# VectorE's attention work and accumulator read placed ahead of the gate's low part

## The chip, the core and the metric

The kernel runs on one core of one Trainium2 chip. The metric is device microseconds. TensorE does the matmuls, VectorE (DVE), ScalarE (ACT) and GpSimd (POOL) the elementwise work, and SyncE (SP) issues the DMAs. Each engine runs its own instructions strictly in the order in which they are written, and the engines meet at semaphores.

## The reference

A linear attention with a decaying state over 4 batches, 8 heads, 768 positions and 48 channels, then two MLPs (384 to 2048 to 384) over the 3072 tokens:

```python
for t in range(S):
    kt, vt, rt, wt = (k[:, :, t], v[:, :, t], r[:, :, t], w[:, :, t])
    cur = np.einsum('bhd,bhe->bhde', u[None] * kt, vt)
    y[:, :, t] = np.einsum('bhd,bhde->bhe', rt, state + cur)
    state = wt[:, :, :, None] * state + np.einsum('bhd,bhe->bhde', kt, vt)
# first MLP
h = x @ w_in
g = np.where(h >= 1, h, np.where(h <= -1, 0.0, (h + 1) ** 2 / 4))
x = g @ w_out
# second MLP
h = x @ w_in
g = h * (1.0 / (1.0 + np.exp(-1.702 * h)))
return g @ w_out
```

## The kernel before

The attention is cut into 24 chunks of 128 positions (6 for each batch). A chunk passes through stages: a scan of its decays on VectorE (`suffixes`, L691), decayed keys on GpSimd (`keys`, L464), a second scan and the decayed queries on VectorE (`queries`, L704 and L712), products on GpSimd (L475, L478, L484), transposed keys on TensorE (L906) that ScalarE copies to `k_nat` (`natural_keys`, L586), scores on TensorE (L927), masked by VectorE (`scores`, L727, twice), the diagonal term (L913 and L914 on TensorE, L719 on VectorE), the finish on TensorE (L942, L948, L958), the result on VectorE (`result`, L737), its high half on ScalarE (`result_hi`, L595) and low half on VectorE (`result_lo`, L743), and the next chunk's state on VectorE (`next_state`, L757 and L760, or L754 alone in the first chunk of a batch). TensorE's scores of a chunk wait for the state of the chunk before it and for `k_nat`.

The MLPs run in 18 tiles: the first MLP takes ten tiles of 1, 1, 2, 2, 3, 3, 3, 3, 3, 3 chunks, the second eight tiles of three. A tile has 16 steps (`FS`), one for each 128 of the 2048 hidden channels, so there are 288 steps. Tiles 0 and 1 (`raw`) use plain fp32 matmuls. From tile 2 on each product is made of three passes over operands that are split in a high and a low part: 9 matmuls for the up projection of a step and 9 for its down projection.

A step s goes round the engines. TensorE makes h (`up`, L976). ScalarE applies the first part of the activation (L619 and L621, or the sigmoid on L624). VectorE finishes it (`gate`, L789 or L793) into `act_r`. ScalarE writes the high part `g_hi` (`high_part`, L602), VectorE the low part `g_lo` (`low_part`, L799: `act_r` minus `g_hi`). TensorE's down projection of the step (L1001) waits for the low part and adds to `acc_ps`. TensorE's order is up(s), attention work due at s, down(s-2). So down(s) comes behind up(s+2). Up(s) waits for the gate of step s-2, which frees its bank of PSUM. At step 2 of each tile ScalarE (L610) and VectorE (`read_acc`, L805) copy the accumulators of the tile before it.

The attention work is laid into the steps by hand: `FINISH[c]` is the step in which chunk c is finished on TensorE, from 5 to 8 steps apart in tiles 1 to 3 and 5 or 6 steps apart after that, and each engine has a table `due` of what it does at which step: on VectorE the queries of the next chunk at FINISH, the result one step after FINISH, the low half of x and the state two steps after it, the scan of the next chunk's decays at 56% of the way between two finishes, scores and diagonal at 75%. The last chunk finishes at step 139. VectorE writes its order in one loop over the steps: low part of s-1, accumulator read, attention work, gate of s, and then slices of the low half of the weights (`split_lo`, L767) in steps 32 to 42 and 148 to 163. GpSimd writes the other slices (L455).

Of the kernel before, what the change touches and what calls it, by code (L numbers as in the profile page):

```python
# [21 lines left out]
FS = FF // P  # L22
# [32 lines left out]
def main_tiles():  # L55
    tiles, first = [], 0
    for n in FIRST_SIZES:
        tiles.append(Tile(len(tiles), 0, first, n, len(tiles) < RAW_TILES, True))
        first += n
    for t in range(TILES):  # L60
        tiles.append(Tile(len(tiles), 1, t * CPT, CPT, False, False))
    return tiles


def plain_tiles():
    return [Tile(t, t // TILES, t % TILES * CPT, CPT, False, False) for t in range(2 * TILES)]
# [34 lines left out]
def wait(engine, sem, value):  # L101

    if value <= 0:
        return
    engine.wait_ge(sem, value)


def build(nc, rkw_in, v_in, u_in, weights_in, out):
# [3 lines left out]
    with ExitStack() as ctx:  # L112
# [66 lines left out]
        def program(chunked):  # L179
            tiles = main_tiles() if chunked else plain_tiles()  # L180
            last1 = max(t.index for t in tiles if t.mlp == 0)
            raws = sum(t.raw for t in tiles)
# [9 lines left out]
            def split(s):  # L192

                return s - raws * FS
# [97 lines left out]
            def part_r(b):  # L292
                return rkw[b][:, 0:NT]
# [4 lines left out]
            def part_w(b):  # L298
                return rkw[b][:, 2 * NT:2 * NT + SCAN].rearrange("p (j c) -> p j c", c=CW)

            def pairs(ap):
                return ap.rearrange("p (j c) -> p j c", j=NJ)
# [19 lines left out]
            def wait_inputs(engine, c):  # L322
                wait(engine, rkw_loaded[c % 2], (c // 2 + 1) * 16)
# [6 lines left out]
            with nc.Block() as block:  # L330
# [348 lines left out]
                def _(dve):  # L679
# [19 lines left out]
                    def queries(c):  # L699

                        b = c % 2
                        wait(dve, seed_done, c + 1)
                        wait(dve, r_dec_done, c)
                        nc.vector.tensor_tensor_scan(prod[:, :, :].rearrange("p j c -> p (j c)"),  # L704
                                                     part_w(b).rearrange("p j c -> p (j c)"),
                                                     seed[:, :, :].rearrange("p j c -> p (j c)"),
                                                     0.0, ALU.mult, ALU.add).then_inc(prod_done, 1)
                        wait(dve, prod_done, c + 1)
                        wait_inputs(dve, c)
                        wait(dve, y_done, c - 1)  # L710
                        wait(dve, aa_done, c - 1)
                        nc.vector.tensor_tensor(pairs(r_dec[b][:, :]), pairs(part_r(b)), prod[:, :, 0:C],  # L712
                                                ALU.mult).then_inc(r_dec_done, 1)
# [62 lines left out]
                    def gate(s, t, f):  # L776
                        h = h_ps[f % 2][:, 0:t.width]
                        if t.mlp == 0:
                            wait(dve, square_done, s + 1)
                            if t.raw:  # L780
                                wait(dve, down_done, s - 5)
                                to = g_raw[:, raw_place(s), :]
                            else:
                                if t.index == raws and f < 2:
                                    wait(dve, down_done, t.step(0) - 4 + 2 * f)
                                wait(dve, g_lo_done, split(s) - 1)
                                wait(dve, g_hi_done, split(s) - 1)
                                to = act_r[:, f % 2, 0:t.width]
                            nc.vector.scalar_tensor_tensor(to, act_c[:, f % 2, 0:t.width], 1.0, h, ALU.min, ALU.max  # L789
                                                           ).then_inc(h_free, 1)  # L790
                        else:
                            wait(dve, sigmoid_done, s - (last1 + 1) * FS + 1)
                            nc.vector.tensor_tensor(act_r[:, f % 2, :], h, act_r[:, f % 2, :], ALU.mult).then_inc(h_free, 1)  # L793

                    def low_part(s, t, f):

                        wait(dve, g_hi_done, split(s) + 1)
                        wait(dve, down_done, s - WR + 1)
                        nc.vector.tensor_tensor(g_lo[:, f % WR, 0:t.width], act_r[:, f % 2, 0:t.width],  # L799
                                                g_hi[:, f % WR, 0:t.width].bitcast(F32), ALU.subtract).then_inc(g_lo_done, 1)  # L800
# [57 lines left out]
                    for t in tiles:  # L858
                        for f in range(FS):
                            s = t.step(f)  # L860
                            if f > 0 and not t.raw:
                                low_part(s - 1, t, f - 1)
                            elif t.index > raws:
                                low_part(s - 1, tiles[t.index - 1], FS - 1)
                            if f == 2 and t.index > 0:
                                read_acc(tiles[t.index - 1])
                            if chunked:
                                for stage, c in due.get(s, ()):
                                    if stage == "result":
                                        result(c)  # L870
                                    elif stage == "result_lo":
                                        result_lo(c)
                                    elif stage == "state":
                                        next_state(c)
                                    elif stage == "suffix":
                                        suffixes(c)
                                    elif stage == "scores":
                                        scores(c)
                                    elif stage == "diagonal":
                                        diagonal(c)  # L880
                                    elif stage == "queries":
                                        queries(c)
                            gate(s, t, f)
                            for n in lo_slots.get(s, ()):
                                if n in on_dve:
                                    split_lo(n)
                            if chunked and t.index == last1 + 1 and f == 4:
                                reduce_flag()
                            if chunked and t.index == last1 + 1 and f == 8:
                                set_flag()  # L890
                            if f == 6 and t.index + 1 in loads:
                                split_x_lo(tiles[t.index + 1])
# [355 lines left out]
```

## Time and profile before

| | |
|---|---|
| median of 3 runs | 975.43 us (973.14 to 977.09) |
| the profiled execution | 972.71 us, span 968.9 us |
| TensorE busy | 932.4 us (96%) |
| VectorE busy | 512.2 us (53%), 848 instructions |
| ScalarE busy | 453.9 us (47%) |
| GpSimd busy | 189.5 us (20%) |

The page's chain of work that ended last lies on TensorE for 87% of the span, 37% on the up projection (L976) and 37% on the down projection (L1001). The line of granted clock shows 9 in all of the 40 slices, but it is a mean for each slice; a short stretch at half clock is seen only in a finer cut. The times in all rows are microseconds from the start of the span, unless a row says that they are nanoseconds.

### The profile page before, as it was taken

Reading aid. Unit: us, or ns where it says so; the run is one execution under the profiler, and the core shown is the slowest. Engines: PE = TensorE matmul, PEld = TensorE weight load, DVE = VectorE, ACT = ScalarE, POOL = GpSimd, SP = SyncE. Lnnn points to the kernel's source line nnn. Section 1 sums busy time; section 2 is a strip of 40 time slices with the busy share of each in tenths; the row PEclk is TensorE's granted clock in tenths of the full one; section 3 lists DMA queues with packets and bytes.
Section 4 is the critical chain, followed back from the end, with each engine's and each line's share of the span. In section 5 each row is a group of like instructions: output and inputs, shape, how many; then the busy total and the mean of one; then the engine's idle time right before and its main releaser. Section 6 shows DMA issues by size and latency. Waiting matters only on the chain.

```text
span 968.9 us, 17206 instructions
## 1 busy us (share of the span) xinstructions
PE 932.4 (96%) x6530; PEld 906.9 (94%) x6530; DVE 512.2 (53%) x848; ACT 453.9 (47%) x945; POOL 189.5 (20%) x173
## 2 busy tenths in 40 slices
PE   4999898999999999999999999999999999999996
PEld 4898888899999999999999999999999999999996
DVE  5577767665666665556645773343434343434332
ACT  3666455545654545555547753333333333333332
POOL 5346333233323222332200220000000000000000
PEclk9999999999999999999999999999999999999999
DMA  6722113131222211312004430101010101010000
GB/s 235 281 71 87 60 57 115 61 97 61 83 68 88 83 60 59 106 60 84 9 5 131 131 99 1 49 1 50 1 50 1 50 1 50 1 49 1 25 1 28
DMA packets 37722, 61.70 MB, mean 64 GB/s; under 512 B 3136, under 2 KB 26368, under 8 KB 37632
## 3 DMA queue, kind: packets, MB, share of 16 engines
q1 hardware_dynamic: 37568, 60.51, 19.3%
q8 instruction: 53, 0.87, 0.4%
q14 instruction: 37, 0.30, 0.1%
q10 hardware_dynamic: 64, 0.02, 0.0%
HBM read 48.82 MB, written 9.44 MB: 60 GB/s over the span
## 4 chain that ended last, share of the span: by engine, by line
PE 87%; ACT 4%; issue 3%; DVE 3%; POOL 1%; DMA 1%; DVEq 0%; ACTq 0%; POOLq 0%
PE acc L1001 37%; PE hid L976 37%; PE att L927 3%; PE att L948 2%; PE att L942 2%; PE hid L971 2%; PE acc L997 2%; PE att L913 1%; PE att L958 1%; ACT act_c L619 1%; ACT squares L571 1%; ACT rk_hi L581 1%; DVE x_r L743 1%; PE att L914 1%; PE att L906 1%
## 5 line engine op out<-in xcount | busy, mean ns | idle before, releaser
L976 PE MATMUL hid<-x_r,w_hi 128*128 128x384 f32 (+1 forms) x1536 | 378.1, 328 | 2.5 <-DVE act_r L789 2.5
L976 PEld LDWEIGHTS hid<-x_r,w_hi 128*128 128x128 f32 x1536 | 273.0, 189 | 3.2 <-POOL w_raw_r L455 1.8
L1001 PE MATMUL acc<-g_hi,w_hi 128*128 128x384 f32 (+1 forms) x768 | 255.6, 333 | 3.9 <-DVE g_lo L799 3.5
L799 DVE TENSOR_TENSOR g_lo<-act_r,g_hi 128x384 fp32r<-128x384 f32 (+1 forms) x256 | 166.4, 650 | 171.0 <-ACT g_hi L602 171.0
L976 PE MATMUL hid<-x_r,w_raw_r 128*128 128x384 f32 (+1 forms) x768 | 252.2, 328 | 0.0
L1001 PE MATMUL acc<-g_lo,w_hi 128*128 128x384 f32 (+1 forms) x768 | 251.8, 328 | 0.0
L1001 PE MATMUL acc<-g_hi,w_raw_r 128*128 128x384 f32 (+1 forms) x768 | 251.8, 328 | 0.0
L602 ACT ACTIVATE g_hi<-act_r 128x384 fp32r<-128x384 f32 (+1 forms) x256 | 130.4, 509 | 179.3 <-DVE act_r L789 106.1
L793 DVE TENSOR_TENSOR act_r<-hid,act_r 128x384 f32<-128x384 f32 x128 | 71.3, 557 | 163.7 <-ACT act_r L624 163.6
L1001 PEld LDWEIGHTS acc<-g_hi,w_hi 128*128 128x128 f32 x768 | 144.4, 188 | 7.5 <-DVE g_lo L799 3.9
L624 ACT ACTIVATE act_r<-hid 128x384 f32<-128x384 f32 x128 | 63.0, 492 | 179.6 <-PE hid L976 179.6
L1001 PEld LDWEIGHTS acc<-g_lo,w_hi 128*128 128x128 f32 x768 | 144.5, 188 | 0.8
L976 PEld LDWEIGHTS hid<-x_r,w_raw_r 128*128 128x128 f32 x768 | 145.0, 189 | 0.0
L1001 PEld LDWEIGHTS acc<-g_hi,w_raw_r 128*128 128x128 f32 x768 | 144.5, 188 | 0.0
L619 ACT ACTIVATE act_c<-hid,one_half 128x384 f32<-128x384 f32 (+2 forms) x160 | 81.8, 511 | 122.8 <-PE hid L976 95.7
L789 DVE SCALAR_TENSOR_TENSOR act_r<-act_c,hid 128x384 f32<-128x384 f32 (+2 forms) x160 | 75.2, 470 | 92.3 <-ACT act_c L621 91.3
L621 ACT ACTIVATE act_c<-act_c 128x384 f32<-128x384 f32 (+2 forms) x160 | 73.7, 460 | 5.1
L475 POOL TENSOR_TENSOR rkw<-rkw 128x512 f32<-128x512 f32 x22 | 28.3, 1284 | 148.3 <-DVE r_dec L712 148.3
L464 POOL TENSOR_TENSOR k_dec<-rkw,suffix 128x512 f32<-128x512 f32 x24 | 28.6, 1191 | 87.0 <-DVE suffix L691 85.5
L455 POOL TENSOR_TENSOR w_raw_r<-w_raw,w_hi 128x768 fp32r<-128x768 f32 x16 | 30.7, 1921 | 61.5 <-ACT w_hi L559 61.5
L484 POOL TENSOR_TENSOR rk_lo<-rkw,rk_hi 128x512 fp32r<-128x512 f32 x22 | 29.0, 1319 | 59.8 <-ACT rk_hi L581 59.8
L927 PEld LDWEIGHTS att<-r_dec,k_dec 64*128 64x128 f32 x384 | 25.0, 196 | 14.7 <-issue 12.4
(84 smaller groups left out, 730.5 us busy)
## 6 DMA issues: line engine op xcount, KB each, us to landing
rkw<-in_rkw SPq DMA_DIRECT2D x23, 770.5 KB, 4.4
vv<-in_v SPq DMA_DIRECT2D x24, 512.0 KB, 4.0
w_raw<-in_weights SPq DMA_DIRECT2D x32, 384.0 KB, 4.1
x_scratch<-acc_out SPq DMA_DIRECT2D x24, 192.0 KB, 2.5
rkw<-x_scratch SPq DMA_DIRECT2D x24, 192.0 KB, 3.4
out<-acc_out SPq DMA_DIRECT2D x7, 576.0 KB, 3.3
x_r<-x_r SPq DMA_DIRECT2D x44, 48.0 KB, 2.2
out<-acc_out SPq DMA_DIRECT2D x3, 192.0 KB, 2.3
```

Source lines behind the costliest of these rows:

```text
L455: nc.gpsimd.tensor_tensor(w_lo[:, n % FS, :], w_raw[:, n % FS, :], w_hi[:, n % FS, :].bitcast(F32), ALU.subtract).then_inc(w_lo_pool, 1)
L484: nc.gpsimd.tensor_tensor(rk_lo[:, :], part_rk(c), rk_hi[:, :].bitcast(F32), ALU.subtract).then_inc(rk_lo_done, 1)
L602: nc.scalar.activation(g_hi[:, f % WR, 0:t.width], act_r[:, f % 2, 0:t.width], ACT.Copy).then_inc(g_hi_done, 1)
L619: nc.scalar.activation(to, h, ACT.Relu, bias=one_half[:, :], scale=0.5).then_inc(half_done, 1)
L621: nc.scalar.activation(to, to, ACT.Square).then_inc(square_done, 1)
L624: nc.scalar.activation(act_r[:, f % 2, :], h, ACT.Sigmoid, scale=1.702).then_inc(sigmoid_done, 1)
L789: nc.vector.scalar_tensor_tensor(to, act_c[:, f % 2, 0:t.width], 1.0, h, ALU.min, ALU.max).then_inc(h_free, 1)
L793: nc.vector.tensor_tensor(act_r[:, f % 2, :], h, act_r[:, f % 2, :], ALU.mult).then_inc(h_free, 1)
L799: nc.vector.tensor_tensor(g_lo[:, f % WR, 0:t.width], act_r[:, f % 2, 0:t.width], g_hi[:, f % WR, 0:t.width].bitcast(F32), ALU.subtract).t ...
L927: last = nc.tensor.matmul(a_banks[hh][:, cols], k_dec[b][rows, cols], r_dec[b][rows, cols], start=True, stop=True)
L976: last = nc.tensor.matmul(h, w, x[:, kc, part, 0:t.width], start=kc == 0 and n == 0, stop=kc == KC - 1 and n == 2)
L1001: last = nc.tensor.matmul(acc, w, g[:, f % WR, 0:t.width], start=f == 0 and n == 0, stop=f == FS - 1 and n == 2)
```

## The change

The two branches that call `low_part` for the step before move behind the accumulator read and the attention work of the step, to just ahead of its gate. The same instructions run on the same engines with the same waits.

```diff
                             s = t.step(f)
-                            if f > 0 and not t.raw:
-                                low_part(s - 1, t, f - 1)
-                            elif t.index > raws:
-                                low_part(s - 1, tiles[t.index - 1], FS - 1)
                             if f == 2 and t.index > 0:
                                 read_acc(tiles[t.index - 1])
                             if chunked:
...
                                     elif stage == "queries":
                                         queries(c)
+                            if f > 0 and not t.raw:
+                                low_part(s - 1, t, f - 1)
+                            elif t.index > raws:
+                                low_part(s - 1, tiles[t.index - 1], FS - 1)
                             gate(s, t, f)
```

## Rows read from the trace of the kernel before

**Rows 1.** Busy time by stretch: us, each engine's busy (instructions), granted clock, DMA.
```profile
85.30:124.56 39.26, 33.73 (x317) 31.64 (x315) 29.38 (x44) 19.25 (x48) 20.10 (x15) 1.00 0.18 56
124.56:127.97 3.41, 3.16 (x17) 2.97 (x19) 1.57 (x5) 2.72 (x7) 0.00 (x0) 0.50 0.32 84
127.97:190.60 62.63, 57.67 (x559) 55.21 (x556) 42.22 (x76) 32.77 (x81) 20.07 (x19) 1.00 0.26 85
190.60:494.60 304.00, 301.62 (x2289) 287.04 (x2288) 187.25 (x304) 161.46 (x332) 90.43 (x84) 1.00 0.22 69
```

**Rows 2.** The chain that ended last: start, length, a projection's 9 matmuls.
```profile
502.40 1.56 PE acc L1001 x9
```

**Rows 3.** Timeline of TensorE near 108.7: start, length, line and operation.
```profile
108.64 0.28 PE L976 MATMUL hid<-x_r,w_raw_r 128*128 128x256 f32 x1
108.76 0.28 PE L1001 MATMUL acc<-g_hi,w_hi 128*128 128x256 f32 x1
```

**Rows 4.** Timeline of TensorE at its waits: in brackets idle time before, releaser.
```profile
96.39 0.39 PE L1001 MATMUL acc<-g_hi,w_hi 128*128 128x256 f32 x1 [0.86 <-DVE g_lo L799]
99.38 0.36 PE L976 MATMUL hid<-x_r,w_hi 128*128 128x256 f32 x1 [1.66 <-DVE act_r L789]
122.81 0.39 PE L1001 MATMUL acc<-g_hi,w_hi 128*128 128x256 f32 x1 [2.59 <-DVE g_lo L799]
124.81 0.56 PE L976 MATMUL hid<-x_r,w_hi 128*128 128x256 f32 x1 [0.66 <-DVE act_r L789]
148.25 0.38 PE L927 MATMUL att<-r_dec,k_dec 64*128 64x128 f32 x2 [1.57 <-DVE state L754]
165.68 0.38 PE L927 MATMUL att<-r_dec,k_dec 64*128 64x128 f32 x2 [1.70 <-DVE state L760]
183.10 0.38 PE L927 MATMUL att<-r_dec,k_dec 64*128 64x128 f32 x2 [1.70 <-DVE state L760]
225.21 0.38 PE L927 MATMUL att<-r_dec,k_dec 64*128 64x128 f32 x2 [0.54 <-DVE state L760]
565.89 0.45 PE L1001 MATMUL acc<-g_hi,w_hi 128*128 128x384 f32 x1 [0.48 <-DVE acc_out L805]
```

**Rows 5.** Timeline of VectorE ahead of the scores at 148.
```profile
146.05 1.00 DVE L799 TENSOR_TENSOR g_lo<-act_r,g_hi 128x256 fp32r<-128x256 f32 x1 [2.72 <-ACT g_hi L602]
146.98 0.68 DVE L743 TENSOR_TENSOR x_r<-x_new,x_r 128x512 fp32r<-128x512 f32 x1
147.58 0.41 DVE L754 TENSOR_TENSOR state<-att,suffix 128x256 f32<-128x256 f32 x1
```

**Rows 6.** Timeline of ScalarE: high half of x, natural keys.
```profile
118.19 0.63 ACT L595 ACTIVATE x_r<-x_new 128x512 fp32r<-128x512 f32 x1 [1.75 <-DVE x_new L737]
...
143.12 0.63 ACT L595 ACTIVATE x_r<-x_new 128x512 fp32r<-128x512 f32 x1 [0.42 <-DVE x_new L737]
...
145.93 0.57 ACT L586 ACTIVATE k_nat<-att 128x512 f32<-128x512 f32 x1
```

**Rows 7.** Timeline of VectorE at four other places, from 107 to 168.
```profile
107.10 0.41 DVE L799 TENSOR_TENSOR g_lo<-act_r,g_hi 128x256 fp32r<-128x256 f32 x1
107.44 1.28 DVE L727 TENSOR_TENSOR a_sb<-att,before 128x512 f32<-128x512 f32 x2
...
117.48 0.68 DVE L737 TENSOR_TENSOR x_new<-att,diag_y 128x512 f32<-128x512 f32 x1
...
121.12 1.64 DVE L799 TENSOR_TENSOR g_lo<-act_r,g_hi 128x256 fp32r<-128x256 f32 x1 [2.63 <-ACT g_hi L602]
122.68 1.65 DVE L743 TENSOR_TENSOR x_r<-x_new,x_r 128x512 fp32r<-128x512 f32 x1
...
166.58 1.23 DVE L691 TENSOR_TENSOR_SCAN suffix<-rkw,restart 128x516 f32<-128x516 f32 x1
```

**Rows 8.** Timeline of GpSimd: a weight slice, decayed keys.
```profile
120.67 1.80 POOL L455 TENSOR_TENSOR w_raw_r<-w_raw,w_hi 128x768 fp32r<-128x768 f32 x1
...
167.98 1.20 POOL L464 TENSOR_TENSOR k_dec<-rkw,suffix 128x512 f32<-128x512 f32 x1 [3.89 <-DVE suffix L691]
```

## The prediction

> **What bounds the kernel now.** I read the busy time by stretch first, then the waits of TensorE and their places, and only then VectorE, ScalarE and GpSimd around these places. TensorE is the bound, but not everywhere. From 190.6 to 494.6 us it is busy 301.6 of 304.0 us [rows 1]. A step there is two projections of 1.56 us, 3.12 us [rows 2]. In the two tiles of two chunks (steps 32 to 63, 85.3 to 190.6 us) a matmul follows the one before in 0.12 us [rows 3], so a step of 18 takes 2.16 us, while VectorE and ScalarE have the same attention work as before: here TensorE waits in earnest. The places that this change can touch are in [rows 4]: 0.86 us for a low part near 96 and 1.66 for a gate near 99; 2.59 for a low part near 123 and 0.66 for a gate near 125; 1.57, 1.70 and 1.70 for a state; 0.54 for a state at 225, and twice more like it (354 and 483, not shown); 0.48 for the accumulator copy at 566. Right behind the longest wait the granted clock is 0.50 for 3.41 us [rows 1]. Everything that the change can give back is in this list: 5.77 us in the first tile of two chunks, 4.97 in the second, 1.62 after it, 0.48 at the switch to the second MLP, and at most half of 3.41 us = 1.71 from the clock. Together 14.55 us, 1.5%.
>
> **What the change moves.** No instruction is added, removed or resized, and none of the moved ones issues a DMA. The low part of step s-1 now stands behind the accumulator read and the attention operations of step s, still ahead of the gate of step s. Steps up to 32 have no low part that moves, so the first 85 us stay. From step 143 on only the accumulator read of each tile changes places with it. The low part is wanted by the down projection two steps later; what hides a late one is the time between its end and that projection. The other side: what is released by a finished attention operation (ScalarE's high half of x, GpSimd's decayed keys, TensorE's scores) comes earlier.
>
> *Waits for a state.* Ahead of the low part at 146.05 VectorE idles for 2.72 us, since ScalarE, at work on its attention operations, delivers the high part late; only behind it come the low half of x (0.68) and the state (0.41), which ends at 147.99 [rows 5]. TensorE starts the scores at 148.25 after 1.57 us of waiting [rows 4]. In the new order the low half of x can start when its high half is written, 143.12 + 0.63 = 143.75 [rows 6], and the state is there by 143.75 + 0.68 + 0.41 = 144.8, or 145.3 in a chunk with two state operations. The low part isn't later for it, it still waits until 146.05. What is late next is the natural keys on ScalarE, ready at 145.93 + 0.57 = 146.50 [rows 6], just under the 146.68 (148.25 - 1.57) at which TensorE arrives. So the whole wait should go, here and in the five others: 1.57 + 2 x 1.70 + 3 x 0.54 = 6.59 us. I take 6.4; bounds 4.0 (ScalarE slipping by about 0.9 us in each of the three early chunks) and 6.6.
>
> *The copy at 566.* It waits for nothing but the last down projection of a tile, but stands behind a low part. Ahead of it, it is done before TensorE needs the bank: 0.48 us [rows 4], bounds 0.3 and 0.5. At the other tile ends TensorE doesn't wait for the copy, and one copy ahead of the low part is inside what is spare.
>
> *The wait of 2.59 near 123.* The low part at 121.12 needs ScalarE's high part, and ScalarE first works through its attention operations, which start with the high half of x at 118.19, after 1.75 us of waiting for the result on line 737 at 117.48 [rows 6, 7]. In the new order that result comes ahead of a low part that takes between 0.41 and 1.64 us [rows 7], so ScalarE's series and the high part come by that much earlier. I take 1.5 of it, since ScalarE's own wait leaves room for 1.75. The gate of the next step stood behind the low half of x, 1.65 us at 122.68 [rows 7]; now it stands right behind the low part, so the 0.66 at the gate go as well. 1.5 + 0.66 = 2.2 us; bounds 0.7 and 3.25.
>
> *The clock.* The fall to 0.50 at 124.56 comes right behind the wait of 2.59 us; those of 0.86 and 1.66 us near 96 and 99 brought none [rows 1, 4]. With about 1.1 us left of the long one I expect none: 1.7 us back, bounds 0 and 1.7.
>
> *The waits near 96 and 99.* The low part waited for at 96.39 now has the low half of x and the state (0.68 + 0.41 or more) ahead of it, hidden in ScalarE's wait or not: its projection starts as today or up to 1.0 us later. The gate waited for at 99.38 stood behind just those operations; now it follows the low part, and the up projection can follow the down projection of 9 x 0.12 = 1.1 us, at 97.5 to 98.5 instead of 99.38. But five steps on the moved work has its price: the two score operations (1.28 us) and the diagonal (the size of line 737's, 0.68) follow a low part that ends at 107.51, and the down projection starts at 108.76 [rows 3, 7]. Only 1.25 us were spare, and the low part gets 1.9 us ahead of it: a new wait of 0.3 to 0.7 us. I take 0.6 net of both; bounds -0.5 and 2.0.
>
> *Locks.* Some operations of VectorE last as long as GpSimd is at work: the low part from 121.12 ends at 122.76, 0.29 us after the end of GpSimd's 1.80 us operation; undisturbed, that at 107.10 takes 0.41 [rows 7, 8]. The new order puts a low part right behind the suffix scan (1.23 us [rows 7]), just when GpSimd starts on the decayed keys (1.20 us [rows 8]), and behind the decayed queries, when it starts on the products. In steps of 3.12 us that fits in: two steps lie between a low part and its projection, so 2 x 0.96 = 1.9 us more are spare than the 1.25 near 108, about 3.1 us, against 1.2 + 1.2 us. In steps of 2.16 us a low part behind a scan may end just when it is wanted, and the gate behind it slips, and with it the score operations that the finish of the chunk waits for. I take -0.7; bounds 0 and -2.5. The Trainium skill says of this ("SBUF — State Buffer", section "SBUF: two separate sides") that the port pair shared by the two engines is an exclusive lock, held for the whole instruction by whoever starts first. The trace agrees, with 1.64 us against 0.41.
>
> **Sum.** 6.4 + 0.5 + 2.2 + 1.7 + 0.6 - 0.7 = 10.7 us. The profiled execution took 972.71 us (span 968.9), which would become 962.0. It is 2.7 us under the median of the runs, 975.43; against that median the forecast is 975.43 - 10.7 = 964.7.
>
> **Rivals.**
>
> *Everything listed goes*: all 14.5 us, 960.9. For it: VectorE is busy only 29.4 of 39.3 us in the first tile of two chunks [rows 1], and a low part may get in ahead of GpSimd. Against it: nothing in the change shortens the wait at 96.
>
> *The small tiles give it back.* ScalarE's natural keys are only 0.18 us ahead of TensorE [rows 4, 6]. If locks hold a gate back by about 1 us, then the next high part and the natural keys, the scores wait for these instead: 3 x 0.8 = 2.4 us; and in the first small tile the moved low parts cost as much as the change gives there, 4.5 us with the clock. 10.7 - 2.4 - 4.5 = 3.8 us, 971.6: within 0.5%.
>
> *It turns slower by the locks.* One mechanism, from 85 to 190 us: each low part behind a scan or behind the decayed queries is held by GpSimd for some 1.2 us, the gate behind it is late, ScalarE's high part is late behind the gate, and so the next low part, a ring that has no time to catch up. It decides once VectorE's own work and the locks fill the time of a chunk. From 128 to 190.6 VectorE is busy 42.2 of 62.6 us [rows 1], 67%; four more locks in a chunk of 17.4 us (scores at 165.68 and 183.10 [rows 4]) are 4.8 us, 28%, in all 95%: near. If the ring holds TensorE for 1.2 us at three places in each of five chunks, 18 us are lost against 14.5 that can be won at most: 979. Against it: GpSimd must be first each time, and VectorE idles 2.3 us and more once in a chunk.
> By the lock rule of the Trainium skill (same page and section) such a low part would lose each time that GpSimd has started first; the trace shows the hold, but not who is first in the new order.
>
> **How the numbers follow.** Forecast 0.58, everything goes 0.18, given back 0.17, slower 0.07. About 0.5% (4.9 us) is what a measurement of this kernel can tell from no change; the three times shown lie between 973.1 and 977.1. Lower end: the full 14.5 us and one more for the scatter of executions, 960.0. Upper end: the second rival, 971.6; most terms at their low bounds together (4.0 + 0.3 + 0.7 + 0 - 0.5 - 0.7 = 3.8 us) give the same. Faster by over 0.5% (under 970.6): forecast, first rival and a little of the second, 0.79. Within 0.5%: 0.15. Slower: 0.06.
>
> **What would show it.** Right: TensorE's waits name no state; the idle time ahead of the low part shrinks in the steps behind a finish, where the low half of x and the state start right behind a gate; no stretch at clock 0.50 near 125; a wait for a low part near 96 still there, one near 123 of about 1 us, a new short one near 108. The 385 us from 584 on stay as long, within 1 us. The locks are right if low parts of over 1 us turn up behind the suffix scans. Wrong: TensorE waiting for the natural keys, or for low parts at many places between 128 and 190; or for any low part after 190, where I count on what is spare.

## The result, and the profile after

The changed kernel takes 959.6 us (median of 4 runs, 958.98 to 959.98) against 974.55 us (median of 4, 973.14 to 977.09): ratio 0.985, interval 0.9835 to 0.9865. It is 15.0 us faster; forecast were 10.7 us and 964.7, with a range that ended at 960.0. The direction was right and the time is 0.4 us outside the range, on the side where everything on the list goes. The forecast was set from the median of three runs, 975.43; a fourth brought that to 974.55, so 0.9 us of the low time come from the starting point and not from the change. The profiled executions, 972.71 and 958.98 us, differ by 13.7 us, their spans (968.9 and 954.6) by 14.3.

The page of the changed kernel, its list of engines and the chain that ended last:

```profile
PE 930.2 (97%) x6530; PEld 906.0 (95%) x6530; DVE 519.3 (54%) x848; ACT 455.6 (48%) x945; POOL 199.5 (21%) x173
...
PE 94%; ACT 2%; DVE 1%; issue 1%; POOL 1%; DMA 1%; SPq 0%; DVEq 0%; ACTq 0%; POOLq 0%
```

TensorE was idle 968.9 - 932.4 = 36.5 us before and is idle 954.6 - 930.2 = 24.4 us now: 12.1 us of the 14.3 are idle time, and 2.2 us are matmuls that run faster. VectorE and GpSimd are busier than before (512.2 and 189.5 us then), with the same instructions: some of them last longer because the other engine is at work. What TensorE loses by it is among the waits below.

The same stretches of time as in [rows 1], which now hold later steps (us, busy time of PE, PEld, DVE, ACT and POOL, granted clock, DMA):

```profile
85.30:124.56 39.26, 36.73 (x347) 34.54 (x347) 31.88 (x49) 22.08 (x55) 21.18 (x16) 1.00 0.26 79
124.56:127.97 3.41, 3.41 (x31) 3.41 (x30) 1.10 (x4) 1.33 (x4) 0.82 (x1) 1.00 0.00 0
127.97:190.60 62.63, 62.63 (x611) 60.11 (x611) 46.09 (x83) 37.85 (x90) 23.89 (x21) 1.00 0.28 87
190.60:494.60 304.00, 304.00 (x2269) 290.33 (x2268) 193.16 (x301) 163.53 (x332) 95.85 (x82) 1.00 0.21 66
```

From 128 to 494.6 us TensorE has no idle time left at all. Before it was idle 62.63 - 57.67 = 4.96 us in the third of these stretches, which is the three waits for a state there [rows 4], and 2.38 us in the fourth, where the list held only 1.62. The clock stays at full.

TensorE's waits from the whole span: total, times, longest, in us (line 1001 is the down projection, 976 the up projection of the three-pass steps, 971 that of the raw tiles; the wait on line 906 is at the start, 6.4 us before):

```profile
PE acc L906 <- POOL k_dec L464: 6.3, 1, 6.3
PE acc L1001 <- DVE g_lo L799: 2.5, 3, 1.4
PE hid L971 <- DMA x<-x: 2.2, 1, 2.2
PE hid L971 <- DVE act_r L789: 1.8, 4, 0.7
...
PE hid L976 <- DVE act_r L789: 0.2, 1, 0.2
```

No state, no accumulator copy, and of the gates of the three-pass steps 0.2 us. The three waits for a low part, and the matmul that follows the first (timeline of TensorE, to set beside [rows 4]):

```profile
96.84 0.39 PE L1001 MATMUL acc<-g_hi,w_hi 128*128 128x256 f32 x1 [1.39 <-DVE g_lo L799]
...
98.02 0.28 PE L976 MATMUL hid<-x_r,w_hi 128*128 128x256 f32 x1
...
107.86 0.39 PE L1001 MATMUL acc<-g_hi,w_hi 128*128 128x256 f32 x1 [0.36 <-DVE g_lo L799]
...
120.17 0.39 PE L1001 MATMUL acc<-g_hi,w_hi 128*128 128x256 f32 x1 [0.77 <-DVE g_lo L799]
```

And the step ahead of a state, which answers to [rows 5] one chunk later, on VectorE, ScalarE and GpSimd:

```profile
153.48 0.42 DVE L789 SCALAR_TENSOR_TENSOR act_r<-act_c,hid 128x256 f32<-128x256 f32 x1 [2.73 <-ACT act_c L621]
154.00 0.69 DVE L743 TENSOR_TENSOR x_r<-x_new,x_r 128x512 fp32r<-128x512 f32 x1
154.61 0.42 DVE L757 TENSOR_TENSOR state_sum<-att,state 128x256 f32<-128x256 f32 x1
155.06 1.09 DVE L760 TENSOR_TENSOR state<-state_sum,suffix 128x256 f32<-128x256 f32 x1
156.26 1.20 DVE L799 TENSOR_TENSOR g_lo<-act_r,g_hi 128x256 fp32r<-128x256 f32 x1
```
```profile
156.14 0.58 ACT L586 ACTIVATE k_nat<-att 128x512 f32<-128x512 f32 x1
```
```profile
154.56 1.31 POOL L484 TENSOR_TENSOR rk_lo<-rkw,rk_hi 128x512 fp32r<-128x512 f32 x1 [2.92 <-ACT rk_hi L581]
155.82 1.36 POOL L502 TENSOR_TENSOR x_sum<-x_sum,x_new 128x512 bf16<-128x512 bf16 x1
```

VectorE no longer idles ahead of this low part: the low half of x starts 0.1 us after the gate, the state ends at 156.15 and the scores start at 157.16, a full microsecond later and with no wait. The idle time isn't all gone, a part of it has moved ahead of the gates: by the pages VectorE idles 171.0 us ahead of low parts before and 90.2 now, but 92.3 and 133.6 us ahead of line 789. The natural keys end at 156.14 + 0.58 = 156.72 on ScalarE, 0.44 us ahead of the scores, so they didn't take the state's place. One price the prediction hadn't named: the state's second operation (line 760) lasts 1.09 us beside GpSimd's products on line 484. In the kernel before it took 0.42:

```profile
165.00 0.42 DVE L760 TENSOR_TENSOR state<-state_sum,suffix 128x256 f32<-128x256 f32 x1
```

That is hidden in the microsecond to spare.

### The profile page after: what moved, and what is told of

It is laid out like the page before. It is cut to its first block, busy times and chain, and to the rows that moved or that the text cites. A ratio compares the mean times of both kernels' runs of the same rounds, so it can differ in the third digit from the quotient of the medians.

```text
span 954.6 us, 17206 instructions
## 1 busy us (share of the span) xinstructions
PE 930.2 (97%) x6530; PEld 906.0 (95%) x6530; DVE 519.3 (54%) x848; ACT 455.6 (48%) x945; POOL 199.5 (21%) x173
## 4 chain that ended last, share of the span: by engine, by line
PE 94%; ACT 2%; DVE 1%; issue 1%; POOL 1%; DMA 1%; SPq 0%; DVEq 0%; ACTq 0%; POOLq 0%
PE acc L1001 40%; PE hid L976 40%; PE att L948 3%; PE att L927 3%; PE att L942 2%; PE hid L971 2%; PE acc L997 2%; PE att L913 1%; PE att L958 1%; PE att L906 1%; PE att L914 1%; DMA rkw<-in_rkw 0%; DVE g_lo L799 0%; ACT act_c L619 0%; ACT w_hi L559 0%
## 5 line engine op out<-in xcount | busy, mean ns | idle before, releaser
L799 DVE TENSOR_TENSOR g_lo<-act_r,g_hi 128x384 fp32r<-128x384 f32 (+1 forms) x256 | 165.7, 647 | 90.2 <-ACT g_hi L602 89.8
L789 DVE SCALAR_TENSOR_TENSOR act_r<-act_c,hid 128x384 f32<-128x384 f32 (+2 forms) x160 | 75.5, 472 | 133.6 <-ACT act_c L621 132.7
L475 POOL TENSOR_TENSOR rkw<-rkw 128x512 f32<-128x512 f32 x22 | 30.9, 1405 | 143.5 <-DVE r_dec L712 143.5
L464 POOL TENSOR_TENSOR k_dec<-rkw,suffix 128x512 f32<-128x512 f32 x24 | 34.5, 1437 | 52.1 <-DVE suffix L691 50.6
L691 DVE TENSOR_TENSOR_SCAN suffix<-rkw,restart 128x516 f32<-128x516 f32 x24 | 30.9, 1287 | 4.3 <-DMA rkw<-in_rkw 4.2
```

The source lines that it names most:

```text
L464: nc.gpsimd.tensor_tensor(pairs(k_dec[c % 2][:, :]), pairs(part_k(c % 2)), after[:, :, 1:CW], ALU.mult).then_inc(k_dec_done, 1)
L475: nc.gpsimd.tensor_tensor(part_rk(c), part_r(b), part_k(b), ALU.mult).then_inc(rk_done, 1)
L691: nc.vector.tensor_tensor_scan(suffix[:, 1:1 + SCAN][:, ::-1], rkw[c % 2][:, 2 * NT + 1:2 * NT + 1 + SCAN][:, ::-1], restart[:, :, :].rear ...
```

## The experiments

Two theories to begin with. One says that each wait of TensorE is ended by a named operation and only moving that one shortens it. The other says that VectorE's idle time ahead of the low part is what counts, and that any work which fills it helps. Two figures are compared throughout: the span of the profiled execution (968.9 us before) and the median of the runs, with the ratio to the kernel before, run alongside, and its 95% interval. Four kernels each move one part alone. The edit is the same in all: the loop over `due` is split in two, one ahead of the low part for the stages named, one behind it.

```diff
+                            # the stages named, ahead
+                            if chunked:
+                                for stage, c in due.get(s, ()):
+                                    if stage == "result_lo":
+                                        result_lo(c)
+                                    elif stage == "state":
+                                        next_state(c)
                             if f > 0 and not t.raw:
                                 low_part(s - 1, t, f - 1)
...
-                                    elif stage == "result_lo":
-                                        result_lo(c)
-                                    elif stage == "state":
-                                        next_state(c)
```

**The copy alone** (a1).

> Of the change only the accumulator read stands ahead of the low part; all attention work stays behind it. First theory (each wait of TensorE is ended by one named operation, and only moving that one shortens it): the wait of 0.48 us for the copy near 566 goes, all others stay, so 0.5 us less: span near 968.4. Rival theory (what counts is that VectorE's idle time ahead of the low part is filled, whichever work fills it): next to nothing is filled by a copy, 0 to 0.5 us. Both say the same here; the run is the base for the others.

972.03 us (median of 10), ratio 0.9976 (0.9965 to 0.9988), span 966.1. The wait at 566 is gone and all others stand to about 0.1 us: 5.1 us for line 760, 3.5 us for the low part with the same longest wait of 2.6. But the span is 2.8 us shorter, not 0.5. In this execution the clock didn't fall at all from 85 to 130 us, though the wait of 2.6 us stood where it was:

```profile
85.00:130.00 45.00, 39.17 (x366) 36.70 (x365) 32.56 (x51) 22.86 (x57) 20.94 (x16) 1.00 0.22 69
```

**Low half of x and state alone** (a2, the diff above).

> Only the low half of x and the state stand ahead of the low part; result, scan, scores, diagonal, queries and the accumulator read stay behind it. First theory: all six waits for a state go (6.6 us) and with them the 0.1 us gaps ahead of the other scores (0.9 us); the gates near 99 and 125 come earlier (some 1.3 us). The low part near 122 still waits for ScalarE, which still waits for the result: over 2 us of waiting there, and the clock falls again for 3.41 us. Span 959.5 to 961. Rival theory: the work moved is 1.5 us of 7.4 a chunk, a fifth, so the gain is nearer 3 us: span near 966.

963.12 us (median of 4), ratio 0.9884 (0.9868 to 0.9901), span 958.6. TensorE's waits name no state and the 0.1 us gaps ahead of the other scores are gone; the low part is still waited for:

```profile
PE acc L1003 <- DVE g_lo L799: 4.1, 2, 2.6
PE att L944 <- DVE diag_y L719: 0.8, 2, 0.5
PE hid L978 <- DVE act_r L789: 0.6, 2, 0.4
```

So the state is by far the largest part of the gain, as the first theory has it (some 10 of 14.3 us by span, 1.7 of it from a clock that stayed up, although the wait of 2.60 us behind which I expected it to fall is still there). That TensorE now waits for the diagonal at two places (0.54 and 0.23 us) wasn't foreseen: with the states on time it reaches the finish sooner, and the score operations and the diagonal still stand behind a low part.

**The result alone** (a3).

> Only the result (line 737) stands ahead of the low part. First theory: the waits for a state stay (6.6 us); ScalarE's series near 118 starts earlier, so the wait near 123 shrinks from 2.59 to about 1, and the clock doesn't fall to half there. Gain 1.5 + 1 to 2 for the clock: span 965.4 to 966.5. Rival theory: one operation of 0.68 us a chunk, under a tenth of the moved work: 1 us or less, span 968 or above.

971.35 us (median of 6), ratio 0.9963 (0.9947 to 0.9979), span 970.3. The wait near 123 is 1.16 us instead of 2.59, and yet the profiled execution isn't shorter than that of the kernel before. The clock fell in three places (stretches of that trace: us, busy times, granted clock, DMA):

```profile
20.50:23.90 3.40, 3.40 (x19) 3.40 (x18) 0.57 (x2) 3.25 (x11) 2.29 (x3) 0.51 0.94 301
99.00:105.80 6.80, 5.91 (x31) 5.30 (x32) 5.05 (x10) 2.92 (x7) 2.25 (x3) 0.50 0.40 127
126.40:129.80 3.40, 3.26 (x19) 3.07 (x21) 1.57 (x4) 2.83 (x7) 0.00 (x0) 0.51 0.37 88
```

The expectation that the clock wouldn't fall without the long wait was wrong, and so the shrinking of the wait alone says little: a slower TensorE also arrives later at it.

**Scans, queries, scores and diagonal alone** (a4).

> Only the scans, the decayed queries, the score operations and the diagonal stand ahead of the low part, 5.2 us of the 7.4 us of moved work in a chunk. First theory: none of TensorE's waits is ended by them, so nothing is gained, and the new wait near 108 (0.36 us in the changed kernel) is paid: span 968.5 to 970. Rival theory: they are most of what fills VectorE's idle time, so most of the 14.3 us is gained: span 958 to 961.

971.66 us (median of 8), ratio 0.9968 (0.9954 to 0.9983), span 967.1, with one fall of the clock (at 99.8) as in the kernel before. This is the run that separates the two theories. All the states are waited for as before (5.1 us for line 760), so the largest part of the moved work fills idle time and brings about 2 us where the second theory wanted 14. But it isn't nothing, as I had written: the longest wait of TensorE is 1.09 us instead of 2.59, and the new wait near 108 that I expected isn't there. TensorE, then VectorE:

```profile
123.34 0.39 PE L1003 MATMUL acc<-g_hi,w_hi 128*128 128x256 f32 x1 [1.09 <-DVE g_lo L799]
```
```profile
121.61 1.68 DVE L799 TENSOR_TENSOR g_lo<-act_r,g_hi 128x256 fp32r<-128x256 f32 x1 [2.64 <-ACT g_hi L602]
```

Counted from the end of the finish on TensorE (line 948 or its like, 113.13 before, 115.15 here) the end of this low part comes 123.28 - 115.15 = 8.1 us later; before it was 122.76 - 113.13 = 9.6, with the result alone ahead 8.2, in the changed kernel 120.12 - 112.31 = 7.8. The queries ahead of the low part let the gate, the weight slice and the result behind it start 1.5 us sooner. So two ways lead to the same early result, and together they give hardly more than each alone, since ScalarE's own work is next.

**Scans and scores back behind, all else ahead** (b1).

> The changed kernel with the scans, queries, score operations and the diagonal moved back behind the low part; copy, result, low half of x and state stay ahead. First theory: the wait of 0.36 us near 108 is made by the score operations alone and goes; the wait near 120 depends on when ScalarE's series starts, counted from the end of the finish on TensorE the low part ended after 9.6 us before, 8.2 with the result ahead, 8.1 with the scans ahead, 7.8 with both, so it grows by 0.4 to about 1.2 us; no wait for a state. Within 0.5 us of the changed kernel's span of 954.6. Rival theory: the scans ahead fill idle time and are worth something by themselves: 2 us or more slower than the changed kernel.

961.01 us (median of 4), ratio 0.9865 (0.984 to 0.989), span 956.6, 2.0 us longer than the changed kernel's. A part of that is the start, which the edit doesn't touch (TensorE waits 7.6 instead of 6.3 us for the first decayed keys, and VectorE's gate of step 32 starts 0.6 us later, at 86.29 instead of 85.69). In the small tiles:

```profile
PE acc L1003 <- DVE g_lo L799: 3.2, 2, 1.7
PE hid L978 <- DVE act_r L789: 0.6, 2, 0.4
PE att L944 <- DVE diag_y L719: 0.5, 2, 0.2
```

The wait near 108 goes as one for a low part and comes back as one for a gate (0.39 us), the one near 120 grows to 1.55, and the diagonal is waited for twice (0.23 and 0.22). With the 1.70 near 97 that makes 4.1 us of waits against 1.39 + 0.36 + 0.77 = 2.5; by the medians the difference is 961.01 - 959.6 = 1.4 us. So having the scans ahead is worth some 1.5 us. The first theory in its strict form (within 0.5 us) was too simple here; its rival's 2 us are met by the spans, but not once the start is taken off.

**Who is first at the lock** (b2, d1). The lock of the prediction shows as an operation of VectorE or GpSimd that lasts until one of the other engine is done. In the changed kernel the low part behind a scan wins by 0.04 us. VectorE:

```profile
159.16 0.18 DVE L697 RECIPROCAL seed<-suffix 128x4 f32<-128x4 f32 x1
159.25 0.41 DVE L799 TENSOR_TENSOR g_lo<-act_r,g_hi 128x256 fp32r<-128x256 f32 x1
```

and GpSimd at the same time, 1.42 us where undisturbed it took 1.20 [rows 8]:

```profile
159.29 1.42 POOL L464 TENSOR_TENSOR k_dec<-rkw,suffix 128x512 f32<-128x512 f32 x1 [1.77 <-DVE suffix L691]
```

Two kernels put writes of zeros between the reciprocal and the low part, from chunk 5 on, one of 128x16 (b2), then three of 128x46 (d1, the diff):

```diff
                                     if stage == "suffix":
                                         suffixes(c)
+                                        if c > 4:
+                                            for k in range(3):
+                                                nc.vector.memset(spacer[:, (c - 5) * 3 + k, :], 0.0)
```

> The changed kernel with one write of 128x16 zeros on VectorE between the scan's reciprocal and the low part, in every chunk from 6 on, some 0.1 us each. It lets GpSimd's decayed keys (which start 0.04 us after the low part in the changed kernel) start first. If who starts first holds the other for a whole instruction, the low part behind each scan ends some 1.1 to 1.4 us later. Theory of the prediction (the lock, once lost, costs TensorE time in the tiles of two chunks): 0.5 to 2.5 us more, span 955 to 957. Rival: even lost it is hidden, since the down projection comes later: span within 0.3 us of 954.6, and no new wait of TensorE.

959.01 us (median of 4), span 954.1. This run decides nothing: the low part still started 0.02 us ahead of GpSimd, beside the write of 0.07 us, so no lock was lost.

> The run with one spacer kept the order of the two engines: the low part still began 0.02 us ahead of GpSimd's decayed keys. Here three writes of 128x46 zeros stand between the scan's reciprocal and the low part, in every chunk from 5 on, so that GpSimd is first. Theory of the prediction: the low part behind each scan ends 1.1 us or more later, and in the tiles of two chunks TensorE waits for it or for the gate behind it, 0.5 to 2.5 us in all: span 955.0 to 957. Rival: the hold is there (low parts of 1.3 us or more behind the scans) and hidden: no new wait of TensorE over 0.2 us, span 954.3 to 954.9.

958.97 us (median of 4), ratio 0.9843 (0.9817 to 0.987), span 955.1. Now GpSimd starts 0.12 us ahead, keeps its 1.20 us, and the low part takes 1.35 instead of 0.41 (VectorE):

```profile
144.57 1.35 DVE L800 TENSOR_TENSOR g_lo<-act_r,g_hi 128x256 fp32r<-128x256 f32 x1
```

TensorE pays for it at one place, the wait near 108:

```profile
108.66 0.39 PE L1005 MATMUL acc<-g_hi,w_hi 128*128 128x256 f32 x1 [0.73 <-DVE g_lo L800]
```

0.73 against 0.36 us; all other waits in the three-pass steps are as in the changed kernel. So a lock that is lost behind every scan from chunk 5 on costs 0.4 us of TensorE's time: far less than the 18 us of the slower rival, and less than the 0.7 us that I took. It is read from the trace alone; the median is no longer than that of the changed kernel (958.97 against 959.6).

**ScalarE's squares one step later** (b3, and b4 with b1's order).

```diff
-                                  ("range", lambda c: FINISH[c - 1] + 1, range(1, CHUNKS)),
+                                  ("range", lambda c: FINISH[c - 1] + 2, range(1, CHUNKS)),
```

and on GpSimd the same with 2 and 3.

> The changed kernel with ScalarE's two sums of squares (lines 571 and 575) due one step later, behind the next gate instead of ahead of the next high part, and GpSimd's addition of them one step later too. Theory: what is left of the waits near 97 and 120 (1.39 and 0.77 us) is ScalarE's series of 2.5 us ahead of the high part; without the squares, 1.6 us of it, the high part is 1.6 us earlier; the wait near 120 goes, that near 97 shrinks to what VectorE's own three operations and GpSimd's holds leave, 0.5 to 1 us: span 953.0 to 953.8. Rival: both waits are GpSimd's holds alone (the low parts take 1.38 and 1.67 us there): no change, 954.6.

958.37 us (median of 4), ratio 0.9835 (0.981 to 0.986), span 954.2. The wait near 120 is gone; that near 97 is 1.39 us, unchanged to the hundredth, though ScalarE's high part was there at 93.98 instead of 94.89. Two new waits in the raw tiles, 1.19 us for a gate near 45 and 0.57 for the natural keys near 62, stand in place of three of 0.71, 0.24 and 0.38 us, and took 0.4 us of the gain back.

> Both edits: scans and scores behind the low part and the squares one step later. Theory: waits near 108 and 120 gone, that near 97 at 0.5 to 1 us: span 952.8 to 953.6. Rival, as for the run with the squares alone: 954.6.

958.3 us (median of 4), span 954.2. Waits of 1.67 us near 97, where I had expected 0.5 to 1, and 0.39 near 109, none near 120: no better than with the scans ahead.

What makes the wait near 97 is seen on VectorE in the changed kernel:

```profile
92.66 1.40 DVE L743 TENSOR_TENSOR x_r<-x_new,x_r 128x512 fp32r<-128x512 f32 x1
93.97 0.41 DVE L757 TENSOR_TENSOR state_sum<-att,state 128x256 f32<-128x256 f32 x1
94.42 1.07 DVE L760 TENSOR_TENSOR state<-state_sum,suffix 128x256 f32<-128x256 f32 x1
95.41 1.38 DVE L799 TENSOR_TENSOR g_lo<-act_r,g_hi 128x256 fp32r<-128x256 f32 x1
```

beside GpSimd:

```profile
91.47 2.03 POOL L455 TENSOR_TENSOR w_raw_r<-w_raw,w_hi 128x768 fp32r<-128x768 f32 x1
93.46 1.74 POOL L484 TENSOR_TENSOR rk_lo<-rkw,rk_hi 128x512 fp32r<-128x512 f32 x1
95.17 1.34 POOL L502 TENSOR_TENSOR x_sum<-x_sum,x_new 128x512 bf16<-128x512 bf16 x1
```

The two take turns: the weight slice on GpSimd, low half of x, products, state, sum, low part, each waiting for the one before (the first state operation, line 757, isn't held: 0.41 us). Three operations of VectorE of 0.68, 0.42 and 0.41 us take 1.40, 1.07 and 1.38.

**Squares later, old order on VectorE** (d2). Is the order needed at all, or would an earlier high part do?

> The kernel before, with its low parts first in each step, and only ScalarE's sums of squares (and GpSimd's addition of them) one step later from chunk 5 on. Theory: the state was late because the low part ahead of it waits for a high part that stands behind ScalarE's series; without the squares the high part and with it low part and state come 1.6 us earlier. So the waits of 1.57 and 1.70 us for a state shrink to 0.1 us or less, those of 0.54 and 0.11 go, the low part near 96 isn't waited for, that near 122 about 1 us; the gates near 99 and 125 and the copy stay: span 958 to 960. Rival: the state is late because of its place on VectorE alone: its waits stay, span 966 to 968.

968.96 us (median of 8), ratio 0.9942 (0.9926 to 0.9959), span 964.9. My theory fell. The waits for a low part shrank as it said, to one of 0.83 us near 120, but the waits for a state shrank by 0.15 us only, to 1.42, 1.55 and 1.54, and the gates are waited for more (3.3 us instead of 2.5). TensorE, VectorE and GpSimd at the first of the states:

```profile
146.33 0.38 PE L927 MATMUL att<-r_dec,k_dec 64*128 64x128 f32 x2 [1.42 <-DVE state L754]
```
```profile
142.84 1.31 DVE L799 TENSOR_TENSOR g_lo<-act_r,g_hi 128x256 fp32r<-128x256 f32 x1 [1.28 <-ACT g_hi L602]
144.08 1.66 DVE L743 TENSOR_TENSOR x_r<-x_new,x_r 128x512 fp32r<-128x512 f32 x1
```
```profile
142.58 1.29 POOL L484 TENSOR_TENSOR rk_lo<-rkw,rk_hi 128x512 fp32r<-128x512 f32 x1 [1.38 <-ACT rk_hi L581]
143.83 1.36 POOL L502 TENSOR_TENSOR x_sum<-x_sum,x_new 128x512 bf16<-128x512 bf16 x1
```

The idle time ahead of the low part fell from 2.72 to 1.28 us, and GpSimd took what was won: an earlier low part meets the products (1.31 us), and the low half of x behind it meets the sum (1.66). In the new order neither low half of x nor state waits for a high part: the low half of x runs in the gap before GpSimd's products, which wait for ScalarE, and takes 0.69 us. The state's last operation does meet the products (1.09 us) and the low part the sum (1.20), but both with time to spare.

**Squares later, result and copy ahead, state behind** (d3).

> As the run with the squares alone, and the accumulator read and the result ahead of the low part; low half of x, state, scans and scores stay behind it. Theory: the low part near 97 has nothing ahead of it but a high part that is on time, so the wait of 1.39 us that the changed kernel has there goes; the series near 118 starts early, so that near 120 goes too; no wait near 108; states within 0.2 us of on time. Span 952.5 to 954.5, at or under the changed kernel. Rival: the state must be ahead of the low part to be on time: waits for it of 0.5 us and more in the second small tile, span above 955.5.

965.35 us (median of 4), ratio 0.9911 (0.9884 to 0.9937), span 961.1. The low part near 97 isn't waited for any more, but the gates are (1.05, 0.88 and 1.26 us) and the states again (1.09, 1.55, 1.54 and three times 0.39). The state must stand ahead.

**The changed kernel with the squares later, from chunk 5 on** (d4).

> The changed kernel with the squares one step later only from chunk 5 on, so that the two new waits that this made in the first 85 us (1.19 us for a gate near 45, 0.57 for the natural keys near 62) are not there. Theory: only the 0.77 us near 120 go, the 1.39 near 97 and 0.36 near 108 stay: they are made on VectorE by the operations ahead of the low part and GpSimd's holds. Span 953.4 to 954.0, 0.8 us under the changed kernel. Rival: the first 85 us cost the same either way: 954.2.

958.08 us (median of 5), ratio 0.9832 (0.981 to 0.9855), span 953.9: the shortest of all. Waits of 1.40 us near 97 and 0.36 near 108 remain, that near 120 is gone. Its interval overlaps that of the changed kernel, so by time alone it is no more than level; what is shown is that the 0.77 us are gone. Its start was slower in this execution (TensorE waits 7.5 and 2.7 us for GpSimd's first decayed keys and products, against 6.3 and 1.1), so the span doesn't show the whole of it.

**Both kernels once more**, for the clock (c1, c2).

> The kernel before once more. Theory: its waits near 96 to 123 make the clock fall to half for 3.41 us at a time, in some executions once, in others more often or not at all (once in the profile shown, not at all with only the copy ahead, three times with only the result ahead). So this profile has the same waits within 0.05 us, and another number or other places of falls, each worth 1.7 us of span. Rival: the fall follows from the wait of 2.59 us each time, at the same place: span 968.9 with one fall right behind 123.

972.18 us, span 968.1. The same waits within 0.05 us but for the one near 123 (2.32 instead of 2.59, since TensorE came later). The clock, in three stretches:

```profile
20.80:24.20 3.40, 3.40 (x18) 3.33 (x17) 0.58 (x2) 3.28 (x10) 2.50 (x3) 0.51 0.99 365
99.30:102.70 3.40, 3.40 (x23) 3.18 (x24) 2.83 (x5) 2.19 (x6) 0.00 (x0) 0.50 0.61 221
122.00:130.00 8.00, 5.56 (x48) 5.04 (x49) 6.06 (x8) 3.69 (x10) 3.35 (x3) 1.00 0.27 84
```

It fell behind the waits of 0.87 and 1.66 us near 96 and 99, which I had called harmless, and not behind the longest one.

> The changed kernel once more. Theory: its waits of 1.39, 0.36 and 0.77 us are too short for the clock to fall, so no stretch at half clock in the middle, span within 0.7 us of 954.6. Rival: falls happen here too, by chance: spans of 956 to 958.

958.84 us, span 954.8: the same three waits (1.39, 0.36, 0.77), and no fall after 24.5 us.

## Why the prediction was wrong, point by point

**What failed.** The step is the one that set the end of the range: "Everything that the change can give back is in this list", 14.55 us, and with it 960.0 as the lower end. The profiled executions differ by 13.7 us although 2.5 us of waits like the listed ones are left, so the list could explain 12.0. (As a gain, 15.0 us lies just inside the 15.4 that the range allowed; as a time, 959.6 lies outside, since the median before moved.)

Three things stand outside the list. First, it held only waits of 0.48 us and more. In front of seven other scores TensorE lost about 0.11 us each time, and these gaps go with the states: in the stretch from 190.6 to 494.6 the idle time fell by 2.38 us, not by 1.62. Second, the idle time ahead of a matmul is a low count of what its wait costs: from the scores at 165.68 to those at 183.10 [rows 4] it is 17.42 us, from 157.16 to 172.83 in the changed kernel 15.67, so 1.75 us come back where the idle time was 1.70. Each of the waits that went gave back about 0.07 us more than its idle time, over the 13 for a state 0.9 us in all.

Third, I priced the fall of the clock as one event behind one wait, 1.7 us. The experiments show it to vary from execution to execution with nearly the same waits: no fall with the copy alone, one near 99 and not near 124 in the kernel before taken again, and, with the result alone ahead, two stretches after 85 us. The times of the kernel before spread over 4 us and more, those of the changed one over 1.0. The profiled execution of before lay 1.8 us under its median, that of the changed kernel 0.6 us under its own. So of the 15.0 us between the medians 1.2 us aren't in the 13.7 between the profiled executions that my sum was made for. That the scatter is the clock's is argued from these traces. The timed runs have none of their own, but each has its span and mean granted clock on record, and they point the same way: of 40 timed runs of the kernel before, those at 0.996 have spans of 968.6 to 969.7 us, the one at 0.986 has 974.5; the changed kernel's four are at 0.997 and 0.998. It isn't the clock alone, as these four still span 954.6 to 955.8.

**Where the 14.3 us of span are.** The same matmul starts earlier in the changed kernel by nothing much up to 85 us, by 6.76 us at the scores of 148.25 (141.49 now), by 10.27 at those of 183.10 (172.83), by 13.16 at those of 482.72 (469.56), by 13.84 at 565.89 (552.05) and by 13.96 at the last, 960.34 (946.38). The remaining 0.35 us lie behind the last matmul, and their cause stays open. So 10.3 us come from the two tiles of two chunks, where the list had 10.74 and 1.71 for the clock and 2.5 stayed, and 2.9 from the tiles of three, where it had 1.62.

**Term by term.** The states: 6.4 taken, 6.59 listed and all gone, with the short gaps about 7.3 of idle time and 8.3 by the matmuls' starts. The mechanism held (state at 156.15, ScalarE's natural keys not late), but its reason was only half of it: d2 shows that the late high part alone isn't it. Made earlier, it only brings low part and low half of x up against GpSimd's products and sum; the state must stand ahead of the low part, as d3 shows too. The copy: gone, as said, 0.5 taken, 0.48 of idle time and 0.8 by the starts. The wait of 2.59 and the gate behind it: 2.2 taken, 3.25 - 0.77 = 2.48 measured; by way of the result and, not foreseen, of the queries as well. The clock: 1.7 taken, 1.7 in the profiled executions, more in the medians. The waits near 96 and 99: the down projection at 96.84 lay between 96.2 and 97.4, the up projection at 98.02 between 97.5 and 98.5, the new wait near 108 at 0.36 between 0.3 and 0.7; 0.6 taken, 2.52 - 1.39 - 0.36 = 0.77 measured. The locks: 0.7 taken as a loss, nothing measured behind the scans, because the low part wins the race by 0.04 us (it takes 0.41 us there in tiles of two chunks, 0.54 in tiles of three, at all 18 places; low parts of over 1 us behind the scans were the sign named for this term). Lost at all 18 places, as in d1, they cost 0.4 us. GpSimd pays instead: its decayed keys take 1437 ns in the mean against 1191. Besides the locks, 0.7 us, the terms off are the states with the short gaps, 1.9, and the copy, 0.3, all to the same side; the two early waits with 2.2 and 0.6 were 0.3 and 0.2 low. The difference between medians and profiles adds 1.2.

**The rivals.** "Everything listed goes", at 960.9, is nearest to the time, yet that is luck: not everything went, 2.5 us of waits for low parts are left, and some 3 us of the 15.0 came from outside the list. "Given back" and "slower" didn't come: the natural keys stayed ahead of TensorE, and the ring of gate, high part and low part had time to catch up. The Trainium skill's rule ("SBUF — State Buffer", section "SBUF: two separate sides") that whoever starts first holds the shared ports for the whole instruction is borne out by d1: 1.35 us against 0.41, once GpSimd starts 0.12 us ahead.

## What to carry to other kernels

In an engine that works its orders strictly in turn, an operation that waits for another engine belongs behind those whose inputs are there, as long as its own user has slack; what it gains is read from the waits that the moved operations end, not from the idle time they fill. When adding up what a change can give back, take the idle time of the whole stretch and not only the waits that stand out (seven gaps of 0.11 us were together more than the wait for the copy), and take even that as a low count. And where the bound engine's clock can fall, price waits by a few executions, since nearly the same waits brought no fall, one or two.

## What was not expected of the hardware

The clock of TensorE fell to 0.50 for 3.4 us behind waits of 0.87 and 1.66 us that lay 3 us apart (c1), and in other executions stayed at full behind a wait of 2.6 us (a1, a2). VectorE and GpSimd took turns at the lock, one instruction each, over six instructions near 95 us. And a write of 128x16 zeros on VectorE (0.07 us) didn't hold up the low part behind it: both started within 0.01 us of each other.
